# The second large product of a fused attention and MoE kernel, by seven block products instead of eight

## What was changed

The second product is done for a pair of token tiles at once. Left operand: two token tiles by two halves of the features (even and odd blocks of 128). Right operand: two halves of the features by two halves of the 400 columns. Seven block products of 8 matmuls of 200 columns replace the eight that two tiles of 16 matmuls of 400 columns amount to. The sums of weight blocks are formed once (`mix`, VectorE), the sums of activations for each feature block as it is activated (VectorE), and the products are put together in the row buffer: two are copied by ScalarE, five are added or subtracted by VectorE, through two PSUM banks in turn. Values are solved in place and have one buffer instead of two; keys by rows share a buffer with the inversion's matrix; the diagonal blocks of the later groups are gathered by ScalarE and turned by one VectorE transpose instead of four. The first state update moves ahead of the first network piece, and the last routing covers two token tiles instead of one. The row buffer's rows hold the 16 logits too, 402 numbers instead of 386. Loads, buffers and semaphores follow.

```diff
-PAIR_PIECES = 3 * NF1
+HB = NF1 // 2
+HALF_N = (DM + NL) // 2
+PRODUCTS = ("a11*(b12-b22)", "a22*(b21-b11)", "(a11+a12)*b22", "(a21+a22)*b11", "(a12-a22)*(b21+b22)", "(a21-a11)*(b11+b12)", "(a11+a22)*(b11+b22)")
+NPR = len(PRODUCTS)
+COPIED = 2
+ADDED = NPR - COPIED
+MIXES = 10
+WOUT_PARTS = [(3, 0, 0), (0, 0, 1), (2, 1, 1), (1, 1, 0)]
+PAIR_PIECES = NF1 + NPR * HB
...
-PARTS = [(g, 0, B) for g in range(NG - 1)] + [(NG - 1, 0, B - 1), (NG - 1, B - 1, B)]
+PARTS = [(g, 0, B) for g in range(NG - 1)] + [(NG - 1, 0, B // 2), (NG - 1, B // 2, B)]
...
-    piece_us = [1.3 if i % PAIR_PIECES < NF1 else 0.67 for i in range(PIECES)]
+    piece_us = [1.3 if i % PAIR_PIECES < NF1 else 0.34 for i in range(PIECES)]
...
+        mlp(10.4)
+        for i in range(MIXES):
+            out.append(("mix", 0, i))
+            if i % 2:
+                mlp(2.6, NF1)
         mlp(100.0, NF1)
-        mlp(2.0)
-        out.append(("state", 0, 0))
+        mlp(2.7)
         out.extend(("k", 1, s) for s in range(4))
...
-                out.extend(("turn", g + 2, q) for q in range(NB))
+                out.append(("gather", g + 2, 0))
+                mlp(2.7)
+                out.append(("turn", g + 2, 0))
+                mlp(2.7)
                 out.append(("norms", g + 2, 0))
...
-        sizes = dict(mk=U * P, mq=U * P, kt=R * P, qt=R * P, k=U * D, v0=U * D, v1=U * D, tdt=U * BS, g=BS * BS, x=BS * BS,
-                     prod=BS * BS // 4, w=U * D, state=R * P, yt=R * P, xt0=KD * B * P)
+        sizes = dict(mk=U * P, mq=U * P, kt=R * P, qt=R * P, v=U * D, xk=U * D, g=BS * BS, prod=BS * BS // 4, tdt=U * BS,
+                     state=R * P, yt=R * P)
...
-        k_sb = views["k"].rearrange("p (a r d) -> p a r d", a=2, r=R)
-        v_sb = [views[n].rearrange("p (a r d) -> p a r d", a=2, r=R) for n in ("v0", "v1")]
+        k_sb = views["xk"].rearrange("p (a r d) -> p a r d", a=2, r=R)
+        v_sb = views["v"].rearrange("p (a r d) -> p a r d", a=2, r=R)
...
-        x_flat = views["x"]
+        x_flat = views["xk"][:, 0:BS * BS]
+        kd = x_flat.rearrange("p (u j) -> p u j", u=U)
...
+        quads = views["ht"].rearrange("p (m c t) -> p m c t", m=HB, c=4)
+        sums = views["sums"].rearrange("p (m t) -> p m t", m=HB)
+        xt = sb("xt", [P, 3, KD, PAIR_T])
...
+        wb = sb("wb", [P, NPR, HB, HALF_N])
...
                 eng.wait_ge(tdt_ready, g)
+                eng.wait_ge(state_mm, g)
+            if g >= TURNED:
+                eng.wait_ge(diag_ready, g + 1)
             eng.memset(x_flat, 0.0).then_inc(inv_step, 1)
...
                 if g + 2 < NG:
-                    load_rows(v_sb[g % 2], v_rows, g + 2, v_loaded[g % 2])
+                    wait(tdt_ready, g + 2)
+                    load_rows(k_sb, k_rows, g + 1, k_loaded)
                     wait(ks_mm, 2 * (g + 1))
                     load_kt(g + 2)
-                if g + 2 < NG:
                     wait(out_mm, 2 * (g + 1) + 1)
                     load_qt(g + 2)
+                    wait(state_mm, g + 2)
+                    load_rows(v_sb, v_rows, g + 2, v_loaded)
                 for half in range(2):
                     move_y(sp, g + 1, half, XT_PARTS)
-                if g + 3 < NG:
-                    wait(state_mm, g + 2)
-                    load_rows(k_sb, k_rows, g + 2, k_loaded)
...
+                elif f >= NF1 and (f - NF1) % HB == HB - 1 and (f - NF1) // HB < COPIED:
+                    i, pr, s = (f - NF1) // HB, 2 * g + pair, 2 * pair
+                    if s == 0 and i == 0:
                         act.wait_ge(rows_free, g + 1)
-                    act.wait_ge(lg_copied, B * g + s + 1)
-                    act.copy(rows[:, s, 0:DM], x2p[:, t, 0:DM]).then_inc(x2_copied, 1)
+                    act.wait_ge(x2_mm, NPR * pr + i + 1)
+                    cols = slice(HALF_N, 2 * HALF_N) if i == 0 else slice(0, HALF_N)
+                    act.copy(rows[:, s:s + 2, cols],
+                             x2p[:, (NPR * pr + i) % 2, 0:HALF_N].unsqueeze(1).broadcast_to([P, 2, HALF_N])).then_inc(x2_copied, 1)
+
+            def gather(g):
+
+                act.wait_ge(state_mm, g)
+                act.wait_ge(k_copied, 4 * g + 4)
+                for q in range(NB):
+                    blk = slice(q * BS, (q + 1) * BS)
+                    ins = act.copy(kd[blk, :, :], mk[blk, :, blk])
+                ins.then_inc(gathered, 1)
...
-            def turn(g, q):
-
-                if q == 0:
-                    dve.wait_ge(inv_step, INV * g)
-                    dve.wait_ge(k_copied, 4 * g + 4)
-                blk = slice(q * BS, (q + 1) * BS)
-                ins = dve.transpose(g_sb[blk, :, :], mk[blk, :, blk].rearrange("p u j -> p j u"))
-                if q == NB - 1:
-                    ins.then_inc(diag_ready, 1)
+            def turn(g):
+
+                dve.wait_ge(inv_step, INV * g)
+                dve.wait_ge(gathered, g - TURNED + 1)
+                dve.transpose(g_sb, kd.rearrange("p u j -> p j u")).then_inc(diag_ready, 1)
...
+                    dve.wait_ge(h_ready, done + 1)
+                    dve.tensor_tensor(sums[:, m, :], ht[:, 2 * m, :], ht[:, 2 * m + 1, :], ALU.add).then_inc(sums_ready, 1)
+                    dve.wait_ge(sums_ready, 2 * done + 1)
+                    dve.tensor_tensor(quads[:, m, 1:3, :], quads[:, m, 1:3, :], quads[:, m, 0:4:3, :], ALU.subtract).then_inc(sums_ready, 1)
+                elif f >= NF1 and (f - NF1) % HB == HB - 1 and (f - NF1) // HB >= COPIED:
+                    i, pr = (f - NF1) // HB, 2 * g + pair
+                    dve.wait_ge(x2_mm, NPR * pr + i + 1)
+                    if i == COPIED:
+                        dve.wait_ge(x2_copied, COPIED * (pr + 1))
+                    if ADDED * pr + i > COPIED:
+                        dve.wait_ge(x2_added, ADDED * pr + i - COPIED)
+                    m = x2p[:, (NPR * pr + i) % 2, 0:HALF_N]
+                    first, second = rows[:, 2 * pair, :], rows[:, 2 * pair + 1, :]
+                    left, right = slice(0, HALF_N), slice(HALF_N, 2 * HALF_N)
+                    for res, op in ([(first[:, right], ALU.add), (first[:, left], ALU.subtract)],
+                                    [(second[:, left], ALU.add), (second[:, right], ALU.subtract)],
+                                    [(first[:, left], ALU.add)], [(second[:, right], ALU.add)],
+                                    [(first[:, left], ALU.add), (second[:, right], ALU.add)])[i - COPIED]:
+                        ins = dve.tensor_tensor(res, res, m, op)
+                    ins.then_inc(x2_added, 1)
+                    if i == COPIED:
+                        dve.wait_ge(sums_ready, 2 * HB * (pr + 1))
+                        dve.wait_ge(x2_mm, NPR * pr + 1)
+                        dve.tensor_tensor(quads[:, :, 0, :], quads[:, :, 0, :], quads[:, :, 3, :], ALU.add).then_inc(last_sum, 1)
+
+            def mix(i):
+
+                j, half = divmod(i, 2)
+                if half == 0:
+                    for w in range(3 if j == 0 else 4):
+                        dve.wait_ge(wout_loaded[w], 16)
+                    dve.wait_ge(weights_ready, 1)
+                    if j:
+                        dve.wait_ge(mixed, 2 * j)
+                m = slice(half * HB // 2, (half + 1) * HB // 2)
+                res, one, two, op = ((5, 3, 0, ALU.add), (0, 0, 2, ALU.subtract), (6, 3, 2, ALU.add), (4, 1, 2, ALU.add), (1, 1, 3, ALU.subtract))[j]
+                dve.tensor_tensor(wb[:, res, m, :], wb[:, one, m, :], wb[:, two, m, :], op).then_inc(mixed, 1)
...
+            add_state(0)
             norms(1)
...
+                if g == 0:
+                    pe.wait_ge(weights_ready, 1)
+                else:
+                    pe.wait_ge(h_copied, pair_done[0] * HB)
                 pe.wait_ge(diag_ready, diagonals[0])
...
-                    t, f = divmod(f - NF1, NF1)
-                    s = B * g + 2 * pair + t
-                    if f == 0:
-                        if s >= 2:
-                            pe.wait_ge(x2_copied, s - 1)
-                            pe.wait_ge(lg_copied, s - 1)
+                    i, m = divmod(f - NF1, HB)
+                    pr = 2 * g + pair
+                    if m == 0:
+                        if i < COPIED and pr >= 1:
+                            pe.wait_ge(x2_added, ADDED * pr + i - 1)
+                        elif i < COPIED:
+                            pe.wait_ge(diag_ready, 2)
+                            pe.wait_ge(mixed, MIXES)
+                        elif i < 2 * COPIED:
+                            pe.wait_ge(x2_copied, COPIED * pr + i - 1)
                         else:
-                            pe.wait_ge(diag_ready, 2)
-                            pe.wait_ge(weights_ready, 1)
-                            for i in range(2):
-                                pe.wait_ge(wout_loaded[i], 16 * 2)
-                        if t == 1 and pair == 0 and g >= 1:
+                            pe.wait_ge(x2_added, ADDED * pr + i - 3)
```

(65 more changed lines are left out.)

88 lines of the change are left out of this document (41 added, 47 removed).

## What the kernel has to compute

```python
for t in range(S):                                   # per batch and head
    y[t] = q[t] @ state
    state = state + beta[t] * outer(kn[t], v[t] - kn[t] @ state)    # kn: k over its norm
x = y.transpose(0, 2, 1, 3).reshape(3072, 384)
h = x @ w_in                                         # 384 -> 2048
x = np.maximum(0.01 * h, h) @ w_out                  # 2048 -> 384: the second large product
logits, eom = x @ w_gate, x @ w_output_gate          # 8 columns each
e = argmax(logits); gate = softmax(logits)[e] * sigmoid(eom[e])
out = gate * (np.maximum(x @ w1[e], 0) @ w2[e])      # 384 -> 1024 -> 384
```

## Where the time went without the edit

| what | value |
|---|---|
| time, median of 3 runs | 1102.41 us (1102.04 to 1106.55) |
| the profiled execution: its own time, its span | 1104.41 us, 1102.7 us |
| TensorE busy (PE) | 1058.8 us, 96% of the span |
| VectorE busy (DVE) | 339.6 us, 31% |
| GpSimd busy (POOL) | 285.1 us, 26% |
| ScalarE busy (ACT) | 181.9 us, 16% |
| chain that ended last: TensorE, VectorE | 92%, 4% |
| of the chain: second product (L1038), first product (L1018) | 24%, 23% |
| mean granted TensorE clock, share of full speed | 0.974 |

### Its profile

One profiled execution on the slowest core, in us unless ns is written; L12 is line 12 of the kernel. 1 busy time (PEld: TensorE's weight loads), 2 busy tenths in 40 slices (PEclk: granted clock), 3 DMA queues, 4 the chain that ended last, 5 costly groups with the idle time before them and its releaser, 6 DMA issues.

```text
span 1102.7 us, 22331 instructions
## 1 busy us (share of the span) xinstructions
PE 1058.8 (96%) x9529; PEld 817.7 (74%) x9529; DVE 339.6 (31%) x768; ACT 181.9 (16%) x358; POOL 285.1 (26%) x419
## 2 busy tenths in 40 slices
PE   6779999999999999999999999999799999999996
PEld 5467688687777778688768776775487878788784
DVE  6723253262624444252606210312211111111110
ACT  4212121121211121123102110111001101010100
POOL 0307702840186007710482000101311101101010
PEclk8678999999999999999999999999999999999998
DMA  6754211420501141022000075000245241011110
GB/s 142 180 141 130 58 30 19 99 59 5 114 0 41 20 90 26 1 60 52 8 1 31 8 258 222 29 0 22 87 147 200 95 149 36 28 41 33 40 36 11
DMA packets 65938, 75.80 MB, mean 69 GB/s; under 512 B 23119, under 2 KB 53553, under 8 KB 65824
## 3 DMA queue, kind: packets, MB, share of 16 engines
q1 hardware_dynamic: 58480, 50.77, 18.2%
q0 software_dynamic: 6912, 23.63, 5.9%
q10 hardware_dynamic: 464, 0.20, 0.1%
HBM read 58.55 MB, written 11.83 MB: 64 GB/s over the span
## 4 chain that ended last, share of the span: by engine, by line
PE 92%; DVE 4%; issue 1%; POOL 1%; DMA 1%; POOLq 0%; SPq 0%; ACT 0%; DVEq 0%
PE x2p L1038 24%; PE hp L1018 23%; PE x2p L1151 13%; PE hp L1161 13%; PE att L971 3%; PE att L962 3%; PE att L905 2%; PE att L987 2%; PE att L982 2%; PE att L937 2%; DVE arena L291 1%; DVE arena L287 1%; PE hp L1134 1%; PE hp L905 1%; PE hp L997 1%
## 5 line engine op out<-in xcount | busy, mean ns | idle before, releaser
L1038 PE MATMUL x2p<-wout,late 128*128 128x400 f32 x768 | 265.8, 502 | 0.0
L1038 PEld LDWEIGHTS x2p<-wout,late 128*128 128x128 f32 x768 | 144.0, 190 | 104.4 <-issue 0.2
L1151 PEld LDWEIGHTS x2p<-arena 128*128 128x128 f32 x1344 | 154.4, 192 | 8.0 <-ACT arena L609 0.8
L1151 PE MATMUL x2p<-arena 128*128 128x128 f32 x1344 | 154.7, 275 | 0.6 <-ACT arena L609 0.6
L1161 PE MATMUL hp<-arena 128*128 128x384 f32 x448 | 149.1, 486 | 0.0
L1018 PE MATMUL hp<-arena,win 128*128 128x256 f32 x576 | 133.3, 388 | 1.7 <-DVE arena L639 1.7
L1018 PE MATMUL hp<-late,win 128*128 128x256 f32 x576 | 128.6, 381 | 0.0
L1018 PEld LDWEIGHTS hp<-arena,win 128*128 128x128 f32 x576 | 109.8, 194 | 18.4 <-issue 1.8
L1161 PEld LDWEIGHTS hp<-arena 128*128 128x128 f32 x448 | 82.9, 190 | 51.9
L1018 PEld LDWEIGHTS hp<-late,win 128*128 128x128 f32 x576 | 108.4, 190 | 16.2
L727 DVE SCALAR_TENSOR_TENSOR late<-late 128x512 f32<-128x512 f32 x96 | 74.1, 772 | 146.2 <-ACT late L543 145.8
(11 more groups left out here) (149 smaller groups left out, 827.8 us busy)
## 6 DMA issues: line engine op xcount, KB each, us to landing
arena<-in_w SPq DMA_DIRECT2D x8, 1536.0 KB, 16.5
arena<-in_w POOLq DMA_DIRECT2D x8, 1536.0 KB, 9.4
arena<-slots SPq DMA_DIRECT2D x29, 193.0 KB, 2.4
arena<-in_qt SPq DMA_DIRECT2D x12, 384.0 KB, 6.5
late<-in_w_out_t SPq DMA_DIRECT2D x6, 512.0 KB, 4.7
win<-in_w_in SPq DMA_DIRECT2D x6, 512.0 KB, 4.2
wout<-in_w_out SPq DMA_DIRECT2D x4, 768.0 KB, 5.4
arena<-in_kt SPq DMA_DIRECT2D x7, 384.0 KB, 4.8
```

What stands on the lines that cost most here:

```text
L1038: ins = pe.matmul(x2p[:, t, 0:DM + NL], ht[:, f, t * P:(t + 1) * P], wout[:, f, :], start=(f == 0), stop=(f == NF1 - 1))
L1151: ins = pe.matmul(x2p[:, m // 4, (m % 4) * P:(m % 4 + 1) * P], w1_sb[e % NW][:, k, m * P:(m + 1) * P], xt2[:, k, :], start=(k == 0), stop= ...
```

## Forecast, written ahead of the run

TensorE, busy for 96% of the span, was taken to bound the kernel where the change acts. 1102.4 - 32 + 14.5 gave about 1084 us, range 1070 to 1099.

## On the chip

Change in run time: +1.1%.

The changed kernel takes 1116.8 us (median of 4 runs, 1110.96 to 1119.03) against 1102.46 us (1102.04 to 1106.55): a ratio (of the mean times) of 1.0113, with a 95% interval of 1.0066 to 1.0161. It is slower by about 1%, where 1084 us was forecast. The profiled execution after took 1119.03 us and its span is 1117.1 us, 14.4 us more than the span before.

A forecast was written before the change was run, and what follows sets the result against it.

The forecast's parts named there:

- 14.5 us of new waits: Added to the kernel's time: 8 us at group starts, 3 us weight sums, 1.5 us last gate, 2 us bank waits.
- One eighth of the product's 258 us: Second product on TensorE: seven block products do the work of eight, so 32 us leave its path.
- VectorE's extra work for a feature pair: VectorE during the second product: about 0.9 us more per feature pair against 2.6 us of TensorE work, fitting on average.
- Forming the weight sums: At the kernel's start: forming the five weight sums costs perhaps 3 us.
- The single buffers delay loads: Single key and value buffers, inversion sharing one: loads delayed, nothing added, as waits for the inverse's transpose were 1.8 us.
- At each group's start: Before the first solve stage: VectorE gains about 2.7 us, some 2 us reach TensorE, in four groups: 8 us.
- The larger last gate: The last gate, made larger by the change, costs 1.5 us.
- bank waits in the products: In the products, waits for banks cost some 2 us.
- The strongest way to slower: VectorE's extra work delays evictions 1 us at seven solve stages of five groups: 35 us, 1119 us; slower had 0.09.

## Afterwards

### Why the prediction was wrong

The forecast was 1084 us, from 32 us saved on TensorE and 14.5 us of new waits; measured were 1116.8 us. The main cause: two single waits of TensorE, 16.8 us for the weight sums and 12.7 us for the third group's inversion, with 4.9 us more for the work behind them at a granted clock of 0.5 to 0.7, 34.4 us in all, gave back more than the 30.6 us that the seven products saved. With the weight sums formed on the 16 logit columns only, the inversion in a buffer of its own and, for the third group, ahead of the scaling of the values, the kernel took 1097.1 us, a ratio of 0.9933 (0.9911 to 0.9956) to the kernel before. That kernel leaves out most of the weight sums and so replaces nothing, but it shows that without the larger part of these two waits the shorter product is a gain.

- *One eighth of the product's 258 us, 32 us, leaves TensorE's path.* Right: a pair's product takes 19.11 instead of 21.66 us, 30.6 us over twelve pairs. Matmuls of 200 columns keep nearly the pace per column of those of 400.
- *VectorE's extra work for a feature pair is 0.9 us and fits on average.* Right while GpSimd is idle (0.42 us for each of the two operations). Beside GpSimd's inversion the same two take 0.74 us each and the activation 1.10 instead of 0.69 us, so the feature pair fills TensorE's 2.6 us by itself. The prediction took its duration from a row without asking what ran beside it. The average held, and it was not what mattered.
- *Forming the weight sums costs perhaps 3 us.* This is the first step that failed: the term was too small by a factor of more than five, for VectorE's queue was crowded just there. Ten additions of 800 columns, 1.4 us each, stand in the same queue as the activations; the wait was 16.8 us, and the 16 matmul records behind it took 2.6 us more, at a granted clock of 0.52. With GpSimd's inversion held back until the sums were formed, the additions took 0.95 us and the wait was 7.1 us; with the sums narrowed and GpSimd beside them it was 6.8 us. So either remedy alone takes about 10 of the 16.8 us away: the queue makes the wait, and the slowing more than doubles it.
- *The single buffers delay loads, but I add nothing, since TensorE's waits for the inverse's transpose were small.* This is the second. A wait of 1.8 us in the kernel before says nothing about slack that the change removes, and the term put at nothing measured 12.7 us in the third group, with 2.3 us of slow work behind it. The values' only buffer is in use until the state product; their load landed at 221.8 us; GpSimd, in order, had their scaling ahead of the inversion, whose norms had been ready since 206.6 us. Load, scaling and inversion together took 54 us from the state product on, where TensorE needed the inverse 44 us after it; in the next group 74 us lie there, and no such wait arose. Giving the inversion its own buffer left the wait at 12.6 us and the time at 1116.7 us; putting the inversion ahead of the scaling cut it to 3.5 us and the time to 1107.5 us; both together, to 2.5 us and 1105.2 us. The late values are the larger part; the shared buffer of keys and inversion is a smaller one, 1 us of waiting, that shows only when the order is mended.
- *At each group's start 2 us of VectorE's backlog reach TensorE, 8 us in all.* Somewhat too much: a later group is 3.7 us shorter (114.5 instead of 118.2 us from its start to the next one's) where its two products save 5.1 us, so 1.4 us are lost in it, of which 0.3 us at the first solve stage and 0.5 us at the rank product are waits in the trace.
- *The larger last gate costs 1.5 us, bank waits in the products 2 us.* Too much: behind the last product 0.8 us were added, and the products' only idle time is the one wait of 16.8 us.
- *The strongest way to slower: 1 us at each of seven solve stages in five groups, 1119 us in all.* The wrong mechanism: apart from the third group's first stage none shows a wait of that size. That this rival's 1119 us lies near the measured time is chance. The loss lay in two places that occur once each, outside the steady state.

The sum of the two traces: 30.6 us saved and 1.9 us of state product moved away from inside the first group; 34.4 us of the two waits and their clock; the first network piece starts 5.9 us later (90.06 against 84.19 us; 1.6 us is the moved state product, and 3 us a wait without a visible releaser, 5.5 us against 2.4 us); 3.7 us of small waits at ranks and solve stages; 0.8 us more behind the last product. That makes 12.3 of the 14.4 us; 2 us are not assigned. Not all of this need be the change's: in the traces of the changed kernel and its six variants the first network piece starts anywhere from 84.1 to 90.1 us, with 2.2 to 6.3 us of that wait without a releaser, so single traces differ by up to 6 us before the new product begins. The two large waits repeat: 16.2 to 16.8 us in the four traces with full sums beside the inversion, 11.9 to 12.7 us in the four with the values scaled first.

What stays open: a kernel with full weight sums, formed where neither the activations nor GpSimd crowd them, was not run, nor one with the second buffer of values put back. What the whole change would bring with both waits gone is therefore not shown; the nearest time is the 1097.1 us of the kernel that leaves most sums out and keeps 6.6 and 2.6 us of the waits.

### What to carry to other kernels

When a change puts work on an engine with room on average, look for the places that occur once: set-up work formed just before its first use, and the first round of a pipeline, where the buffers that were merged are needed earliest. Follow an in-order queue item by item: a load that comes later holds back everything that stands behind its user, also work that doesn't need it. And take a duration from a row only with what the neighbouring engine does at that time; the same instruction had two prices here, and the dear one applied where it mattered.

### What the runs showed of the hardware that was not expected

VectorE and GpSimd slowed each other where VectorE's operands lay in SBUF. An addition of 256 columns with both operands in SBUF took 0.42 us with GpSimd idle and up to 0.83 us beside its inversion, one of 800 columns 0.95 and 1.40 us, and an activation of 512 columns, 0.69 us elsewhere, took 3.00 us beside a GpSimd multiplication of 2.77 us, a four-column instruction 2.61 us instead of 0.16 us beside the same multiplication in another kernel. GpSimd paid as well: a step of its inversion on 255 columns took 0.64 us with VectorE idle and 1.27 us beside the sums. Additions with one operand in PSUM stayed at 0.36 us beside the inversion. The Trainium skill, page "SBUF — State Buffer", section "Who interferes with whom", says that a VectorE instruction with two SBUF inputs contends with a GpSimd instruction that reads SBUF, as its second input comes through a read port that the two share under an exclusive lock. The traces agree, in the 3.00 us beside 2.77 us above all, and in the additions out of PSUM that were not touched.

The clock of TensorE fell after single waits, and not after all of about the same length: a wait of 2.56 us was followed by work at granted clocks of 0.50 and 0.58 (2.77 and 4.70 us in place of 1.55 and 2.86), a wait of 2.54 us at the same place in another kernel by work at 1.00 (1.80 and 2.86 us). So such a wait cost either about 2.5 us or, with the clock, 5.6 us, each seen in one execution.
